# Joined query and key products, one mask for two chunks, and a reordered front in a linear-attention and two-MoE kernel

## The diff under test

- Keys and queries of a unit share one tile, and one DVE instruction per level makes both halves: five instructions over 256 elements a partition for ten over 128. In PSUM the tables of powers change places.
- The two psA banks become one tensor, and one mask instruction covers both chunks (640 elements a partition) for two of 320. Scores signal once a unit.
- For units 0 to 3, the state steps stand between level products on DVE, as do the four steps of the gates; a unit's low part is made (`evacuate`) in its own iteration and not at the start of the next.
- ACT issues the first load of `nat` itself and writes the power tables ahead of `un`; `un` is made in two parts, of 96 and 288 columns. POOL makes `values(0)` ahead of `keys_for_states(0)`.
- POOL clears four `nat` buffers (eight memsets) and no longer six (twelve); ACT clears the other two, ahead of unit 0.
- PE's warm-up matmuls over 512 columns go from four to one, beside three over 96 columns, and `keep_warm` is gone. `update(0)` comes after `local`.
- The moves of the first tile's tail rows go out in smaller parts, after earlier units.
- `WHI_AT` and `WLO_UNIT` stay; all `w_lo` are made on POOL in both kernels.

```diff
-            def keys(v):
-                b, g = v % 2, v % GP
-                dve.wait_ge(rk_in[home(v)], 32 * loads(v))
+            def level(v, l):
+
+                b, g, n = v % 2, v % GP, LV[l]
+                if l == 0:
+                    dve.wait_ge(rk_in[home(v)], 32 * loads(v))
+                ins = nc.vector.tensor_tensor(qk[:, b, :, l, :].rearrange("p k (m h) -> p k m h", h=n // 2),
+                                              halves(rkT[home(v)], n), powers(g, n), ALU.mult)
+                if l == NL - 1:
+                    ins.then_inc(qk_done, 1)
+
+            def levels(v):
                 for l in range(NL):
...
+            def mask(u):
+                dve.wait_ge(a_mm, u + 1)
+                if u:
+                    dve.wait_ge(b_mm, u)
+                else:
                     dve.wait_ge(lmask_got, 16)
...
+                nc.vector.tensor_tensor(am[:, :, :], psAB[:, :, 0:LW], lmask[:, :].unsqueeze(1).broadcast_to(
+                    [P, 2, LW]), ALU.mult).then_inc(am_done, 1)
...
-            keys(0)
-            queries(0)
-            keys(1)
+            levels(0)
             dots(0)
-            queries(1)
+            for l in range(3):
+                level(1, l)
             for u in range(LAG):
+                gating = u == 1
+                mask(u)
+                if u == 0:
+                    level(1, 3)
+                    level(1, 4)
+                state(u, 0)
                 if u:
-                    evacuate(u - 1)
-                mask(2 * u)
-                mask(2 * u + 1)
-                states(u)
-                if u == 1:
-                    gates()
+                    level(u + 1, 3)
+                state(u, 1)
+                if u:
+                    level(u + 1, 4)
+                state(u, 2)
                 dots(u + 1)
-                keys(u + 2)
-                queries(u + 2)
+                state(u, 3)
...
+                level(u + 2, 0)
...
+                level(u + 2, 1)
...
+                evacuate(u)
...
+                level(u + 2, 2)
...
             # POOL
-            for b in range(EARLY):
+            for b in range(FRONT):
                 for p in range(0, P, SC):
                     nc.gpsimd.memset(nat[b][p:p + HS, K_BEFORE:, :], 0.0).then_inc(padded, 1)
...
             queries_for_states(0)
+            values(0)
             wait(pool, pn_done, 1)
             keys_for_states(0)
-            values(0)
...
             # ACT
+            for to, rows in nat_parts(0):
+                act.dma_start(to, rows).then_inc(nat_in[0], 16)
+            act.wait_ge(table, TABLES - 1)
+            tables = psP[0:DP, :].rearrange("p (g n) -> p g n", g=GP)
+            nc.scalar.copy(tables[:, :, 0:HS], pw[:, :, 0:HS]).then_inc(pr_done, 1)
+            nc.scalar.copy(tables[:, :, HS:SC], pw[:, :, HS - 1::-1]).then_inc(pr_done, 1)
             act.wait_ge(un_mm, 1)
-            nc.scalar.copy(un[:, :, :].rearrange("p i d -> p (i d)"), psH2[1][:, 0:GP * D2]).then_inc(un_done, 1)
+            nc.scalar.copy(un[:, 0, :], psH2[1][:, 0:D2]).then_inc(un_done, 1)
...
             # PE
-            warm_up(2)
+            clear(psW2[0], 0, 512)
+            for bank, at in [(psW2[1], 0), (psA[0], LW), (psA[1], LW)]:
+                clear(bank, at, 2 * D)
...
-            pe.matmul(psH2[1][:, 0:GP * D2], ones, un_row, start=True, stop=True).then_inc(un_mm, 1)
-            warm_up(2, 2)
+            pe.matmul(psH2[1][:, 0:D2], ones, un_row[:, 0:D2], start=True, stop=True).then_inc(un_mm, 1)
...
             scores(0)
-            pe.wait_ge(pn_done, 1)
-            pe.wait_ge(un_done, 1)
-            keep_warm(LW)
-            keep_warm(LW)
-            update(0)
...
-                    if 0 < u < LAG:
-                        if u == 2:
-                            pe.wait_ge(gateT_done, 1)
-                        keep_warm(LW)
```

More of the change, by code:

```diff
@@ L57 @@
 EARLY = 6
+FRONT = 4
 ADDED_BY_PE = 6
@@ L152, in region @@
             return arena[0:rows, a:a + n]
-        kc = region(2 * NL * LC, DP).rearrange("p (b l n) -> p b l n", b=2, l=NL)
-        rs = region(2 * NL * LC, DP).rearrange("p (b l n) -> p b l n", b=2, l=NL)
+        qk = region(4 * NL * LC, DP).rearrange("p (b k l n) -> p b k l n", b=2, k=2, l=NL)
+        rs, kc = qk[:, :, 0, :, :], qk[:, :, 1, :, :]
         rkT = [region(2 * TW, DP) for _ in range(2)]
         rkT += [gated[0:DP, i, :] for i in range(2)] + [lead_rk[:, i, :] for i in range(2)]
-        kT = [a[:, 0:TW] for a in rkT]
-        rT = [a[:, TW:2 * TW] for a in rkT]
+        rT = [a[:, 0:TW] for a in rkT]
+        kT = [a[:, TW:2 * TW] for a in rkT]
         nat = [region(5 * CW) for _ in range(2)] + [acc[:, 5 * CW * i:5 * CW * (i + 1)] for i in range(EARLY - 2)]
@@ L176, in build @@
         psH2 = [psYH[:, 1, :], ps("psH1")]
-        psA = [ps(f"psA{i}") for i in range(2)]
+        psAB = ctx.enter_context(nc.psum_tensor("psAB", [P, 2, 512], F32))
+        psA = [psAB[:, i, :] for i in range(2)]
         psW2 = [ps(f"psW{i}") for i in range(2)]
@@ L208, in build @@
         padded = sem("padded")
-        kc_done = sem("kc_done")
-        rs_done = sem("rs_done")
+        zeroed = sem("zeroed")
+        qk_done = sem("qk_done")
         r0_done = sem("r0_done")
@@ L251, in second, with halves, powers @@
             return lvl(ap, b)[:, :, b // 2:b]
-        def first(ap, b):
-            return lvl(ap, b)[:, :, 0:b // 2]
+        def halves(ap, n):
+            return ap[:, n // 2:2 * TW - n // 2].rearrange("p (k m h) -> p k m h", k=2, h=n // 2)[:, :, 0::2, :]
         def even_odd(ap):
             return ap.rearrange("p (s t two) -> p s two t", s=2, two=2)
-        def powers(g, k):
-            return psP[0:DP, :].rearrange("p (g n) -> p g n", g=GP)[:, g:g + 1, k * HS:(k + 1) * HS]
+        def powers(g, n):
+            both = psP[0:DP, g * CH:g * CH + 2 * SC - n].rearrange("p (k m) -> p k m", k=2)[:, :, 0:n // 2]
+            return both.unsqueeze(2).broadcast_to([DP, 2, TW // n, n // 2])
         def heads_of(u):
@@ L276, in x_unit, with tails @@
             return x3[rows, k, :] if qq == 0 else x[rows, k, qq - 1, t * TW:(t + 1) * TW]
-        def tails(t, heads=(0, 1)):
+        def tails(t, heads, groups):
             part = HP - D
@@ L282, in tails, with nat_parts @@
                      x3[HP * hd + part * g:HP * hd + part * (g + 1), :, :].bitcast(F32))
-                    for hd in heads for g in range(KT)]
+                    for hd in heads for g in groups]
+        def nat_parts(v):
+            b = nat[home(v)]
+            return [(b[:, 0:NOW, :].rearrange("p a s -> p (a s)"), nat_rows[v])] + [
+                (b[p + HS:p + SC, K_BEFORE:, :].rearrange("p a s -> p (a s)"), nat_rows[v, p:p + HS, K_NOW * CW:]) for p in range(0, P, SC)]
         def y_unit(rows):
@@ L326, in load_rk @@
                 if old is not None:
-                    sp.wait_ge(kc_done, old + 1)
-                    sp.wait_ge(rs_done, old + 1)
+                    sp.wait_ge(qk_done, old + 1)
                     sp.wait_ge(r0_done, old + 1)
@@ L337, in load_nat @@
                     sp.wait_ge(u_mm, old + 1)
[L338 to L341, removed]
+                for to, rows in nat_parts(v):
+                    sp.dma_start(to, rows).then_inc(nat_in[b], 16)
             def load_vl(v):
@@ L347, in load_vl, with move_tails @@
                 sp.dma_start(vl[b], v_l[v]).then_inc(vl_in[b], 16)
+            def move_tails(t, heads, groups):
+                for to, rows in tails(t, heads, groups):
+                    sp.dma_start(to, rows).then_inc(moved, 16)
             def move_tail(t):
                 sp.wait_ge(xlo_done, GP * t + GP - 1)
-                for to, rows in tails(t):
-                    sp.dma_start(to, rows).then_inc(moved, 16)
+                move_tails(t, (0, 1), range(KT))
             sp.dma_start(wc[:, :], w_t).then_inc(w_in, 16)
@@ L357, in _ @@
             sp.dma_start(un_row, u_row).then_inc(un_in, 16)
-            load_nat(0)
             sp.dma_start(ident[:, :], ident_in).then_inc(ident_got, 16)
@@ L365, in _ @@
             load_nat(2)
+            sp.dma_start(dpn[:, :, :], dp).then_inc(dp_in, 16)
             load_vl(1)
-            sp.dma_start(dpn[:, :, :], dp).then_inc(dp_in, 16)
             load_weights(0)
@@ L376, in _ @@
             sp.wait_ge(xlo_done, 1)
-            for to, rows in tails(0, (1,)):
-                sp.dma_start(to, rows).then_inc(moved, 16)
+            move_tails(0, (1,), range(KT))
+            move_tails(0, (0,), [KT - 1])
+            load_rk(5)
+            sp.wait_ge(xlo_done, 2)
+            move_tails(0, (0,), [0])
             load_weights(2)
[L380 to L383, removed]
+            sp.wait_ge(xlo_done, 3)
+            move_tails(0, (0,), [1])
             load_nat(5)
@@ L441, in products @@
                 wait(pool, nat_in[home(v)], 48 * loads(v))
+                if v == FRONT:
+                    wait(pool, zeroed, 2 * (EARLY - FRONT))
```

(138 more changed lines are left out.)

3 lines of the change are left out of this document (removed).

## The computation

```python
# attention: batch 2, heads 8, seq 768, head_dim 48
for t in range(S):
    kt, vt, rt = (k[:, :, t], v[:, :, t], r[:, :, t])
    cur = np.einsum('bhd,bhe->bhde', u[None] * kt, vt)
    y[:, :, t] = np.einsum('bhd,bhde->bhe', rt, state + cur)
    state = w[None, :, :, None] * state + np.einsum('bhd,bhe->bhde', kt, vt)
# gated MoE: tokens 1536, model 384, experts 4, ff 1024
p = domain_probs / (domain_probs.sum(-1, keepdims=True) + 1e-09)
for e in range(E):
    h = np.maximum(x @ w1[e], 0.0)
    out += p[:, e:e + 1] * (h @ w2[e])
# last layer: 384 -> 2048 -> 384
h = x @ w_in
g = np.where(h > 0.0, h, alpha * (np.exp(np.minimum(h, 0.0)) - 1.0))
return g @ w_out
```

## Baseline

| | before |
|---|---|
| time, median of 3 runs | 689.72 us |
| the profiled execution: its time / its span | 690.99 us / 689.2 us |
| PE busy | 674.5 us (98%) |
| DVE busy | 334.3 us (49%) |
| ACT busy | 173.8 us (25%) |
| POOL busy | 198.4 us (29%) |
| chain that ended last | PE 92%, DVE 3%, POOL 3%, issue 2%, ACT 1% |

### Its profile

One profiled execution on the slowest core, in us unless ns is written; L12 is line 12 of the kernel. 1 busy time (PEld: TensorE's weight loads), 2 busy tenths in 40 slices (PEclk: granted clock), 3 DMA queues, 4 the chain that ended last, 5 costly groups with the idle time before them and its releaser, 6 DMA issues.

```text
span 689.2 us, 14665 instructions
## 1 busy us (share of the span) xinstructions
PE 674.5 (98%) x5757; PEld 573.0 (83%) x5757; DVE 334.3 (49%) x796; ACT 173.8 (25%) x305; POOL 198.4 (29%) x250
## 2 busy tenths in 40 slices
PE   8798999999999999999999999999999999999997
PEld 4598999999988888888888888888888887888886
DVE  6976887886221314142232423232555455545454
ACT  2231111111341112321112311213432234423231
POOL 7897666665260001510002600005400004400000
PEclk9999999999999999999999999999999999999999
DMA  7585654442450000220001400002300002001001
GB/s 228 164 258 170 207 153 118 153 126 63 167 161 1 0 0 17 97 68 0 0 0 46 126 11 0 0 0 68 115 1 0 0 0 91 1 0 46 24 21 46
DMA packets 26256, 47.34 MB, mean 69 GB/s; under 512 B 4145, under 2 KB 15586, under 8 KB 26082
## 3 DMA queue, kind: packets, MB, share of 16 engines
q1 hardware_dynamic: 26210, 46.70, 21.9%
HBM read 43.12 MB, written 2.38 MB: 66 GB/s over the span
## 4 chain that ended last, share of the span: by engine, by line
PE 92%; DVE 3%; POOL 3%; issue 2%; ACT 1%; POOLq 0%; DVEq 0%
PE psW L859 11%; PE psW L860 10%; PE psW L861 10%; PE psYH L861 8%; PE psYH L860 8%; PE psYH L859 8%; PE psA L861 6%; PE psA L860 6%; PE psA L859 6%; PE psH L861 4%; PE psH L860 4%; PE psH L859 4%; PE psYH L931 2%; PE psA L896 2%; PE psYH L951 1%
## 5 line engine op out<-in xcount | busy, mean ns | idle before, releaser
L433 POOL TENSOR_TENSOR w_lo<-raw,w_hi 128x768 fp32r<-128x768 f32 x48 | 90.5, 1898 | 349.6 <-ACT w_hi L750 349.2
L859 PE MATMUL psW<-h_hi,w_hi 128*128 128x512 f32 (+1 forms) x384 | 137.0, 357 | 0.5 <-DVE h_lo L718 0.4
L860 PE MATMUL psW<-h_lo,w_hi 128*128 128x512 f32 (+1 forms) x384 | 134.5, 350 | 0.6 <-issue 0.6
L861 PE MATMUL psW<-h_hi,w_lo 128*128 128x512 f32 (+1 forms) x384 | 134.4, 350 | 0.0
L859 PEld LDWEIGHTS psW<-h_hi,w_hi 128*128 128x128 f32 x384 | 72.8, 190 | 12.5 <-issue 1.0
L860 PEld LDWEIGHTS psW<-h_lo,w_hi 128*128 128x128 f32 x384 | 72.8, 190 | 10.1 <-issue 0.8
L861 PEld LDWEIGHTS psW<-h_hi,w_lo 128*128 128x128 f32 x384 | 72.9, 190 | 9.3
L675 DVE SCALAR_TENSOR_TENSOR h_lo<-psA,h_hi 128x512 fp32r<-128x512 f32 x36 | 24.9, 692 | 102.1 <-ACT h_hi L772 102.1
L859 PE MATMUL psA<-x,w_hi 128*128 x180 | 70.0, 389 | 0.0
L860 PE MATMUL psA<-x,w_hi 128*128 x180 | 70.0, 389 | 0.0
L861 PE MATMUL psA<-x,w_lo 128*128 x180 | 70.0, 389 | 0.0
(11 more groups left out here) (128 smaller groups left out, 1107.5 us busy)
## 6 DMA issues: line engine op xcount, KB each, us to landing
raw<-in_w_units SPq DMA_DIRECT2D x48, 384.0 KB, 3.0
arena<-in_rows SPq DMA_DIRECT2D x20, 288.0 KB, 2.9
arena<-in_v_l SPq DMA_DIRECT2D x20, 240.0 KB, 3.4
arena<-p_scratch SPq DMA_DIRECT2D x1, 2304.0 KB, 9.7
out<-acc SPq DMA_DIRECT2D x9, 256.0 KB, 2.1
arena<-in_k_t SPq DMA_DIRECT2D x20, 112.0 KB, 2.3
arena<-in_r_t SPq DMA_DIRECT2D x20, 112.0 KB, 3.0
arena<-in_rows SPq DMA_DIRECT2D x40, 48.0 KB, 2.7
```

Source lines behind the costliest of these rows:

```text
L433: nc.gpsimd.tensor_tensor(w_lo[:, f, :], raw[:, f % RAW, :], w_hi[:, f, :].bitcast(F32), ALU.subtract).then_inc(w_done, 1)
L859: pe.matmul(o, a_hi, b_hi, start=start, stop=False, skip_group_check=True)
L860: pe.matmul(o, a_hi, b_lo, start=False, stop=False, skip_group_check=True)
L861: return pe.matmul(o, a_lo, b_hi, start=False, stop=stop, skip_group_check=True)
```

## Expected

POOL was taken to bound the front up to about 58 us and PE the rest. Values of unit 3 coming 4.5 us earlier gave 689.7 - 4.5 = 685.2 us, range 681.5 to 689.

## Timing with the edit

Run time stayed within half a per cent, down by 0.29%.

| | before | after |
|---|---|---|
| time, median (15 runs each) | 689.36 us | 686.75 us |
| lowest and highest run | 687.72, 692.9 us | 684.9, 689.93 us |
| ratio after to before, 95% interval | | 0.9971, 0.9958 to 0.9984 |
| the profiled execution: time / span | 690.99 / 689.2 us | 686.53 / 684.6 us |
| POOL's last low part of the first group ends | 57.75 us | 55.74 us |

The change makes the kernel 0.29% faster, 2.0 us by the ratio (the medians differ by 2.6 us). In slices of the span the profile hardly differs; what moved lies in the first four.

What follows compares the result with a forecast made beforehand.

Steps and rivals of the forecast that it cites:

- POOL sets the end: Before about 58 us: POOL works without a gap from unit 3's values (25.84 us) to the last low part (57.75 us).
- the front alone can gain: From about 58 us on PE is the limit, 9 tenths busy in nearly every slice, and keeps its work.
- PE was said to wait for the low parts: End of the front: PE's first expert steps wait for POOL's low parts of the first group, done at 57.75 us.
- removing the warm-ups brings values of unit 0 forward by 4.9 us: Ahead of unit 0: some 5 us of warm-up matmuls go; POOL's values of unit 0 come at about 7.5 instead of 12.41 us.
- not at 4.8: DVE's start: tables no longer wait for the broadcast, so its products begin at about 4.8 instead of 7.95 us.
- The memsets that left POOL were said to add nothing: POOL's start: the memsets taken off it ran beside its waits, so they add no gain.
- DVE then takes 4.7 us a unit: Units after POOL's values of unit 0: DVE sets the pace, near 4.7 us a unit.
- unit 1 giving back only some: At unit 1: some of the lead is lost, as states and mask of unit 0 wait for PE; no separate size.
- values of unit 3 come 4.5 us earlier, at 21.3 us: POOL's values of unit 3: at 21.3 us, 4.5 us earlier; this is the whole gain in the sum.
- The clock was named only as a way to a slower end: Front and early expert steps: PE granted half speed without filling matmuls, about 698 us; chance 0.06 of slower by over 1%.
- joining saves at most about 0.5 us a unit: DVE's products: 280 ns for 128 elements, 418 for 256, so about 0.5 us a unit at best, the mask less.

## Looking back

### Why the prediction was half right

**That POOL sets the end, and that the front alone can gain: right in the main.** The time was forecast to follow POOL's scaled values `vv` of unit 3 and the eight low parts of weights behind them. Over eight kernels (before, changed, and six variants) the end of the last low part lay between 54.05 and 57.75 us, and in the six without a long stop of PE near 57 us the rest of the kernel took 628.3 to 629.0 us. With the change that end came 2.0 us earlier, and the kernel took 2.0 us less by the ratio (689.36 to 686.75 us in medians). One detail was off: PE was said to wait for the low parts, but its last wait there is for POOL's decayed keys `ks` of unit 7, made behind seven of them. It ends at 51.62 us for 53.68 us, the same 2.1 us earlier.

**That removing the warm-ups brings values of unit 0 forward by 4.9 us: nearly right.** They came 4.3 us earlier, 8.11 for 12.41 us. Three waits there are for DMA. The decay row reached DVE 0.83 us later than before (3.33 for 2.50 us), in the kernel in which ACT issues three loads at the same moment; whether these are the reason was not tried. DVE then idled 0.63 us for the queries' load and began its products at 5.57 us, not at 4.8. And PE waited 0.67 us for the row `u`, for whose broadcast POOL's products ahead of the values wait. The memsets that left POOL were said to add nothing. POOL's memsets ended at 6.28 us before and end at 4.41 us now, and its first product starts at 5.33 us, so at least the last 0.95 us of the twelve would have stood in its way; no run had the change without this part.

**The step that failed: that DVE then takes 4.7 us a unit, unit 1 giving back only some, so that values of unit 3 come 4.5 us earlier, at 21.3 us.** They came 2.06 us earlier, at 23.78 us. Of the 2.5 us between forecast and trace, 0.6 were already there at unit 0 and 1.9 arose in the three steps behind it. From values of unit 0 to values of unit 1 took 6.8 us. DVE did not set that step: it waited 2.0 us for the scores and 1.0 us for the state additions, because PE worked through transposes, broadcast, scores, the matmuls of `local` and the state additions from 7.40 to 13.46 us. Only behind them came DVE's dots of unit 1 (the sums `q` that the values need). The start of the change alone, without DVE's part, shows the loss by itself: 4.45 us of lead at unit 0, 1.33 at unit 1, 0.95 at unit 3, and 688.35 us against 689.34.

**The main cause of the measured outcome** is this: the start moves POOL's first values 4.3 us forward, but the loop of scores, mask, output and low part that DVE and PE run together starts only 2.0 us earlier (DVE's low part of the output of unit 0 at 15.50 for 17.51 us), and that loop paces the units (in five of the eight kernels values of unit 3 follow this low part by 8.1 to 8.4 us); those 2.0 us are what arrives at the last low part (55.74 for 57.75 us) and in the time. When the dots of unit 1 were put ahead of everything that waits for PE, values of unit 1 came 2.6 us earlier, those of unit 3 0.56 us, and the time did not fall (687.07 us).

**The clock was named only as a way to a slower end; it took part of the gain.** In the changed kernel's profile a pair of `local` matmuls (128 columns each) took 0.63 us up to 13 us and 0.39 us from 16 us on, so PE went through its whole row at the 1.2 GHz level:

```profile
11.85 0.63 PE L953 MATMUL psYH<-ident,vv 128*128 128x128 f32 x2
...
16.53 0.39 PE L953 MATMUL psYH<-ident,vv 128*128 128x128 f32 x2
```

In the kernel before, with its warm-ups ahead, the scores of unit 0 ran at full pace, 0.81 us where the changed kernel took 1.34:

```profile
11.13 0.81 PE L896 MATMUL psA<-arena 48*64 48x64 f32 x40
```

So the removed warm-ups had stood ahead of a row at full pace, and part of what they gave up came back as a slower row. The granted clock in the profile reads 1.00 for 10 to 20 us and does not show it; in a variant that makes most of the second broadcast later, granted 0.50 from 9 to 20 us, the same pair took 0.64 us. With the long matmuls of zeros put back, PE was at full pace from about 5.5 us in the profiled execution, the low part of unit 0 came 2.4 us earlier, values of unit 3 at 22.13 us, and this execution took 684.81 us; with short ones in the idle gaps, 22.10 us and 684.31 us. So about 1.65 of the 2.5 us that the forecast has too much were there in these two executions, in which PE was at full pace early. It is seen in one profile of each, and not in the average: the medians of the two kernels are 688.04 and 686.80 us, neither below the changed kernel's 686.75. The Trainium skill, "TensorE: Matmul & The Clock Gate", Part 1, "What's actually happening", says that "the default state is throttled, and activity releases the throttle" and that the point of release varies by ±500 ns. The traces agree with the first in that every kernel began at half pace. They show a far wider spread than the second: with the same matmuls in the first 4.7 us, the full pace came at about 5.5 us in the kernel with short matmuls of zeros in the gaps and after 13 us in the changed kernel.

**That joining saves at most about 0.5 us a unit: right as a bound, but without a term of its own in the sum.** The two durations that the forecast sets side by side (280 and 418 ns) make 0.7 us for ten against five, not 0.5; but back to back ten products took 2.06 us a unit and five take 1.73 us, 0.33 us less. Joined instructions alone brought values of unit 3 0.65 us forward and 0.9 us in the median (688.39 for 689.28 us). The start alone (0.93 us) and the joining alone (0.59 us) make 1.5 of the 2.0 us at the last low part; DVE's new order was not run alone.

**What stays open.** Each kernel was profiled once, so how often an execution has the early pace is not known. Nor is why PE stops for nothing that the profile shows: 1.69 us near 57 us in the kernel before, and 1.10, 1.51 and 0.66 us inside the output matmuls of units 1, 2 and 3 in the changed kernel. The stop of 1.10 us lies on the chain of waits to values of unit 3, and the kernel before has none in its front. The instruction queue moves a packet between 16 and 19 us in both kernels, while the DMA engines are busy almost without a break; whether PE's stops have to do with it was not tried.

### What to carry to other kernels

Work taken off the start helps only as far as the slowest loop behind it starts earlier: follow one unit through all engines that it crosses (here to its low part, 2.0 us earlier) and not the first engine that comes free (4.3 us earlier). Where matmuls of zeros are taken out ahead of a serial row of PE work, price that row at both clock levels. And where two profiled spans differ by more than their medians, look for a milestone that every trace has, and set the spans against it.

### What the runs showed of the hardware that was not expected

- Not all of the early lead was kept. In the changed kernel POOL waits 3.57 us for the rows of unit 9, whose load is issued behind six moves of tail rows, and PE then waits 0.92 us for POOL. Timelines of POOL, then of PE:

```profile
63.90 0.60 POOL L456 TENSOR_TENSOR rk<-arena 128x192 f32<-128x192 f32 x1 [3.57 <-DMA arena<-in_rows]
```

```profile
66.21 0.38 PE L914 MATMUL psAB<-arena,ks 64*48 64x48 f32 x11 [0.92 <-POOL ks L469]
```

  In the kernel before the same products began at 64.73 us: the lead there is 0.83 us, and PE has no such wait.
- The pace of PE in the first 25 us did not follow the edits alone. It was full from about 5.5 us with the long matmuls of zeros, but only from about 10.5 us in the kernel before, which has the same matmuls up to 5.3 us. With most of the second broadcast made later it was full at 6.6 us, then granted 0.50 from 9 to 20 us, in an execution that took 690.46 us while the median of its kernel is 686.79.
